# Chunked attention on TensorE as a loop of six trips, with the gate products behind it

### What does this kernel compute?

```python
B, H, S, DH = 4, 8, 576, 64            # N = B*S = 2304 tokens, D = H*DH = 512
scores = q @ k.T / sqrt(DH)
gamma = 1 - 2.0 ** (-5 - arange(H))
ret = scores * where(i >= j, gamma ** (i - j), 0)
x = (ret @ v)                          # to (2304, 512), heads side by side

logits = x @ w_gate                    # E = 8
P = exp(logits - logits.max())         # then 8 Sinkhorn rounds over rows and columns
out = sum over e of P[:, e] * (relu(x @ w1[e]) @ w2[e])
# second mixture: the same with argmax routing, one expert per token
```

### Which lines change?

TensorE's part of the attention becomes a loop of six trips of six chunks, with its semaphore waits against registers. Every chunk now has a state and a cross product (for the first chunk of a batch with a state of zeros). The chunks are taken in the order of the gate groups, so that two batches are under way at a time; VectorE keeps the state of the batch that is left in `SV`. QKV buffers are six instead of nine, and keys are transposed two chunks ahead instead of three. The first five gates stand behind the loop, each copied whole to SBUF by ScalarE, and 15 matmuls with a selection matrix (`pick`, 128x8) sum the four partial results and put tokens on partitions in one; VectorE makes one copy of the result. The sixth gate stays where it was.

```diff
+ORDER = ([(0, c) for c in range(SPLIT)] + [(1, c) for c in range(SPLIT)] +
+         [(0, c) for c in range(SPLIT, NC)] + [(2, c) for c in range(2 * SPLIT - NC)] +
+         [(1, c) for c in range(SPLIT, NC)] + [(3, c) for c in range(2 * SPLIT - NC)] +
+         [(2, c) for c in range(2 * SPLIT - NC, NC)] + [(3, c) for c in range(2 * SPLIT - NC, NC)])
...
-        GB, GATE_FREE = (1, 1, 1, 0, 1, 1), (0, 4, 8, 0, 12, 20)
+        GATES = [(g // 2, g % 2, SPLIT * g + SPLIT - 1) for g in range(NG)]
+        GBANK, LOGITS = (1, 7, 6, 2, 3), 4
...
+            def load_chunk(n):
+                if n >= RING:
+                    sp.wait_ge(s_stp, n - RING + 1)
+                sp.dma_start(QKV[n % RING][:, :, :, :], qkv[ORDER[n][0], ORDER[n][1]]).then_inc(s_qkv[n % RING], 16)
...
+            def gate_copy(g):
+
+                act.wait_ge(s_gate, g + 1)
+                nc.scalar.activation(GS[g][:, :], bank[GBANK[g]][:, 0:W], ACT.Copy).then_inc(s_gcopy, 1)
...
             def state(n):
 
-                c = n % NC
-                dve.wait_ge(s_sk, n + 3)
-                if c == 0:
-                    ins = nc.vector.tensor_copy(ST[1][:, :, :, :], SK[n % 3][:, :, 0:2, :])
+                (b, c), (b1, c1) = ORDER[n], ORDER[n + 1]
+                old, new = ST[n % 3], ST[(n + 1) % 3]
+                dve.wait_ge(s_st, n + 1)
+                if b1 == b:
+                    dve.wait_ge(s_sk, n + 2)
+                    nc.vector.tensor_tensor(new[:, :, :, :], old[:, :, :, :], SK[n % 3][:, :, 0:2, :],
+                                            ALU.add).then_inc(s_st, 1)
+                    return
+                if c1 > 0:
+                    ins = nc.vector.tensor_copy(new[:, :, :, :], SV[b1 % 2][:, :, :, :])
                 else:
...
-            def gate_sum(g, part):
...
-            def gate_tokens(g, parts):
...
+            def gate_tokens():
+
+                dve.wait_ge(s_sel, 1)
+                nc.vector.tensor_copy(LX[:, 0:(NG - 1) * TPB, 0:E],
+                                      bank[LOGITS][:, 0:(NG - 1) * TPB * E].rearrange("p (t e) -> p t e", e=E)
+                                      ).then_inc(s_lgt, 1)
...
+            def tokens_first(g):
+
+                pe.wait_ge(s_gcopy, g + 1)
+                for t in range(TPB):
+                    at = (g * TPB + t) * E
+                    last = mm(bank[LOGITS][:, at:at + E], GS[g][:, t * P:(t + 1) * P], pick, start=True, stop=True,
+                              skip_group_check=True)
+                return last
...
+            def chunk(trip, j):
+
+                n = trip * RING + j
+                for ahead in range(1, 4):
+                    pe.to_reg(n + ahead)
+                pe.wait_ge(s_id, 16)
+                pe.wait_ge(s_vd, n + 2)
+                pe.wait_ge(s_sk, n + 2)
+                state((j + 1) % RING)
+                pe.wait_ge(s_id, 16)
+                pe.wait_ge(s_qT, n + 3)
+                keys((j + 2) % RING)
+                pe.wait_ge(s_id, 16)
+                pe.wait_ge(s_pt, n + 1)
+                scores((j + 1) % RING)
+                pe.wait_ge(s_id, 16)
                 pe.wait_ge(s_x, n + 2)
...
+                pe.wait_ge(s_st, n + 1)
...
+                pe.wait_ge(s_id, 16)
+                pe.wait_ge(s_cross, n + 1)
...
-            for n in range(B * NC):
-                chunk(n)
-                for g in range(NG - 1):
-                    if n == GATES[g][2] + 1:
-                        gate(g)
-            pe.wait_ge(s_x, 1 + B * NC)
+            with pe.Fori(0, TRIPS) as trip:
+                for j in range(RING):
+                    chunk(trip, j)
+            for g in range(NG - 1):
+                gate(g)
+            pe.wait_ge(s_x, 2 + CHUNKS)
+            for g in range(NG - 1):
+                last = tokens_first(g)
+            last.then_inc(s_sel, 1)
```

More of the change, by code:

```diff
@@ L46 @@
 RING = 6
+CHUNKS = B * NC
+TRIPS = CHUNKS // RING
+SPLIT = W // C
+ORDER = ([(0, c) for c in range(SPLIT)] + [(1, c) for c in range(SPLIT)] +
+         [(0, c) for c in range(SPLIT, NC)] + [(2, c) for c in range(2 * SPLIT - NC)] +
+         [(1, c) for c in range(SPLIT, NC)] + [(3, c) for c in range(2 * SPLIT - NC)] +
+         [(2, c) for c in range(2 * SPLIT - NC, NC)] + [(3, c) for c in range(2 * SPLIT - NC, NC)])
+assert len(ORDER) == CHUNKS and SPLIT == RING
 EPS = 1e-9
@@ L78, in tables @@
     causal = (row[:, None] <= i[None, :]).astype(float)
-    attn = np.concatenate([qdecay.reshape(P, -1), cdecay.reshape(P, -1), vdecay.reshape(P, -1), causal], 1)
+    attn = np.concatenate([qdecay.reshape(P, -1), cdecay.reshape(P, -1), vdecay.reshape(P, -1), causal,
+                           np.arange(P)[:, None] % SQ == np.arange(E)[None, :]], 1)
     p = np.arange(P)
@@ L164, in build @@
         assert 4 * 6 * D <= RSTEP and a + 4 * D <= at_h
-        GS, _ = place("GS", [2 * SQ, W], F32, at_c + 3 * 4 * W)
+        GS = [place(f"GS{g}", [P, W], F32, at_w1b + g * 4 * W)[0] for g in range(NG - 1)]
         QKV = []
         a = at_xtail
-        for c in range(NC - 1):
+        for c in range(RING):
             t, a = place(f"QKV{c}", [P, 3, G, C], F32, a)
@@ L180, in w1_source @@
             return (w1raw2, Sf2) if fixed(k, 1) else (w1raw, Sf)
-        t, a = place(f"QKV{NC - 1}", [P, 3, G, C], F32, at_w1b)
-        QKV.append(t)
+        a = at_w1b
         VD, QT, SK, ST, PT, qd = [], [], [], [], [], []
@@ L197, in build @@
             ST.append(t)
+        SV = []
         for s in range(2):
@@ L203, in build @@
             qd.append(t)
+        for s in range(2):
+            t, a = place(f"SV{s}", [P, 2, 2, DH], F32, a)
+            SV.append(t)
         assert a <= at_c + 3 * 4 * W
@@ L216, in build @@
         causal = atab[:, o:o + C]
+        o += C
+        pick = atab[:, o:o + E]
+        assert o >= W
         GS_last, g_end = place("GS_last", [2 * SQ, W], F32, a - 4 * attn_tab.shape[1])
@@ L341, in build @@
         s_id, s_kT, s_sk, s_cross = sem("s_id"), sem("s_kT"), sem("s_sk"), sem("s_cross")
-        s_qkv = [sem(f"s_qkv{c}") for c in range(NC)]
+        s_qkv = [sem(f"s_qkv{c}") for c in range(RING)]
         s_qd, s_qT, s_vd = sem("s_qd"), sem("s_qT"), sem("s_vd")
@@ L353, in build @@
         s_wgz, s_wgh, s_gate, s_lgt, s_gs = (sem(f"s_{x}") for x in ("wgz", "wgh", "gate", "lgt", "gs"))
-        s_gcopy, s_gsum = sem("s_gcopy"), sem("s_gsum")
+        s_gcopy, s_sel = sem("s_gcopy"), sem("s_sel")
         s_mx, s_gmx, s_nmx, s_exp = sem("s_mx"), sem("s_gmx"), sem("s_nmx"), sem("s_exp")
@@ L375, in build @@
         SC, OB, SKB = (2, 3), (4, 5), (6, 7)
-        GB, GATE_FREE = (1, 1, 1, 0, 1, 1), (0, 4, 8, 0, 12, 20)
-        def states(n):
-            return n // NC * (NC - 1) + min(n % NC, NC - 1)
         def both(two, n=4):
@@ L402, in build @@
         w2f = w22.rearrange("e (a p) d -> e p a d", p=P)
-        GATES = ((0, 0, 5), (0, 1, 14), (1, 0, 20), (2, 0, 26), (1, 1, 29), (2, 1, 35))
+        GATES = [(g // 2, g % 2, SPLIT * g + SPLIT - 1) for g in range(NG)]
+        GBANK, LOGITS = (1, 7, 6, 2, 3), 4
         def weights_landed(p):
@@ L453, in _ @@
             sp.dma_start(atab[:, :], attn_tab).then_inc(s_atab, 16)
-            load_chunk(0, 0)
+            load_chunk(0)
             sp.dma_start(ktab[:, 0:P], keep_tab[:, 0:P]).then_inc(s_id, 16)
-            for c in range(1, NC):
-                load_chunk(0, c)
             sp.dma_start(wgraw[:, :, :], wg1.rearrange("(a p) e -> p a e", p=P)).then_inc(s_wg1, 16)
[L459 to L463, removed]
+            for n in range(1, CHUNKS):
+                load_chunk(n)
             load_w1(0, 0)
@@ L466, in _ @@
             sp.wait_ge(s_sum, 1)
-            sp.wait_ge(s_o, (B - 1) * NC + 6)
+            sp.wait_ge(s_stp, CHUNKS)
             sp.dma_start(w1raw2[:, :, :], w1v[0, 1]).then_inc(s_w1raw, 16)
@@ L556, in _, with decay_q, decay_v @@
             pool.wait_ge(s_atab, 16)
-            def decay_q(b, c, n):
-                pool.wait_ge(s_qkv[c], 16 * (b + 1))
-                nc.gpsimd.tensor_tensor(QT[n % RING][:, :, :], QKV[c][:, 0, :, :], qd[c][:, :, :],
+            def decay_q(n):
+                c = ORDER[n][1]
+                pool.wait_ge(s_qkv[n % RING], 16 * (n // RING + 1))
+                if c > 0:
+                    pool.wait_ge(s_qd, c)
+                if n >= RING:
+                    pool.wait_ge(s_o, n - RING + 1)
+                nc.gpsimd.tensor_tensor(QT[n % RING][:, :, :], QKV[n % RING][:, 0, :, :], qd[c][:, :, :],
                                         ALU.mult).then_inc(s_qT, 1)
-            def decay_v(b, c, n):
-                pool.wait_ge(s_qkv[c], 16 * (b + 1))
+            def decay_v(n):
+                c = ORDER[n][1]
                 nc.gpsimd.tensor_tensor(VD[n % RING][:, :, :, :].rearrange("p a o d -> p (a o) d"),
-                                        QKV[c][:, 2, :, :], vdecay[:, c, :].unsqueeze(2).to_broadcast([P, 4, DH]),
```

(211 more changed lines are left out.)

### What did one profiled run look like?

One profiled execution on the slowest core, in us unless ns is written; L12 is line 12 of the kernel. 1 busy time (PEld: TensorE's weight loads), 2 busy tenths in 40 slices (PEclk: granted clock), 3 DMA queues, 4 the chain that ended last, 5 costly groups with the idle time before them and its releaser, 6 DMA issues. The chain is left out here.

```text
span 1908.9 us, 33504 instructions
## 1 busy us (share of the span) xinstructions
PE 1866.7 (98%) x12142; PEld 1676.6 (88%) x12142; DVE 1198.4 (63%) x2215; ACT 660.6 (35%) x1150; POOL 1091.8 (57%) x938
## 2 busy tenths in 40 slices
PE   6789999999999999999999999999999999999997
PEld 6679989999999999999999999999999999888997
DVE  3676666665667778775565677877756565533533
ACT  3443343333334333333333433333333332323221
POOL 5756666665677667666666776666766663211111
PEclk9999999999999999999999999999999999999999
DMA  5424445555554222221221222222223223412752
GB/s 187 134 73 134 156 148 157 164 165 159 158 158 144 67 67 83 72 89 57 74 80 66 66 78 67 83 67 67 89 88 102 96 72 111 149 44 73 260 176 70
DMA packets 123151, 207.54 MB, mean 109 GB/s; under 512 B 8798, under 2 KB 58334, under 8 KB 123040
## 3 DMA queue, kind: packets, MB, share of 16 engines
q1 hardware_dynamic: 118000, 190.51, 31.0%
q0 software_dynamic: 5040, 15.51, 2.4%
HBM read 157.85 MB, written 49.19 MB: 108 GB/s over the span
## 5 line engine op out<-in xcount | busy, mean ns | idle before, releaser
L1302 DVE SCALAR_TENSOR_TENSOR acc<-pair,Pw,acc 128x512 f32<-128x512 f32 x516 | 386.1, 751 | 233.6 <-PE pair L1640 221.9
L1640 PE MATMUL pair<-W2H,HL 128*128 128x512 f32 x1152 | 450.1, 391 | 0.0
L1639 PE MATMUL pair<-W2L,HH 128*128 128x512 f32 x1152 | 450.0, 391 | 0.0
L1638 PE MATMUL pair<-W2H,HH 128*128 128x512 f32 x1152 | 449.3, 390 | 0.5 <-DVE acc L1296 0.5
L616 POOL TENSOR_TENSOR W1L<-w1raw,W1H 128x512 fp32r<-128x512 f32 (+1 forms) x190 | 192.0, 1031 | 325.3 <-ACT W1H L786 325.3
L1615 PE MATMUL pair<-XHa,W1H 128*128 128x384 f32 x960 | 322.0, 335 | 1.9 <-issue 1.5
L1617 PE MATMUL pair<-XLa,W1H 128*128 128x384 f32 x960 | 321.5, 335 | 0.0
L1619 PE MATMUL pair<-XHa,W1L 128*128 128x384 f32 x960 | 321.4, 335 | 0.0
L809 ACT ACTIVATE HH<-c 128x384 fp32r<-128x384 f32 x288 | 150.9, 526 | 488.6 <-PE pair L1640 324.2
L1640 PEld LDWEIGHTS pair<-W2H,HL 128*128 128x128 f32 x1152 | 216.2, 188 | 45.3
L1638 PEld LDWEIGHTS pair<-W2H,HH 128*128 128x128 f32 x1152 | 216.4, 188 | 43.1 <-DVE acc L1296 0.7
(11 more groups left out here) (214 smaller groups left out, 2922.7 us busy)
## 6 DMA issues: line engine op xcount, KB each, us to landing
w1raw<-in_moe_w SPq DMA_DIRECT2D x96, 512.0 KB, 4.5
w2raw<-in_moe_w SPq DMA_DIRECT2D x96, 512.0 KB, 3.7
sorted_rows<-blank SPq DMA_DIRECT2D x147, 257.0 KB, 3.9
Wa<-in_moe_w SPq DMA_DIRECT2D x7, 2048.0 KB, 8.5
Wb<-in_moe_w SPq DMA_DIRECT2D x7, 2048.0 KB, 9.6
QKV<-qkv SPq DMA_DIRECT2D x36, 384.0 KB, 3.6
nxt<-sorted_rows POOLq DMA_DIRECT2D x23, 257.0 KB, 3.0
Wa<-in_moe_w SPq DMA_DIRECT2D x4, 512.0 KB, 3.4
```

What stands on the lines that cost most here:

```text
L1302: ins = nc.vector.scalar_tensor_tensor(tile, psum, weight, tile, ALU.mult, ALU.add)
L1638: mm(dst, HH[:, h, tok], W2H[s][:, m, :], start=(m == 0), stop=False)
L1639: mm(dst, HH[:, h, tok], W2L[s][:, m, :], start=False, stop=False)
L1640: last = mm(dst, HL[:, h, tok], W2H[s][:, m, :], start=False, stop=(m == 1))
```

### How fast was the old version?

| | before |
|---|---|
| time, median of 3 runs | 1911.84 us (1911.63 to 1912.97) |
| profiled execution | 1910.71 us, span 1908.9 us |
| PE busy | 1866.7 us, 98% of the span |
| DVE, ACT, POOL busy | 1198.4, 660.6, 1091.8 us |
| PE busy from 11 to 104.8 us (the chunks) | 68.89 of 93.80 us |
| DVE, ACT, POOL busy there | 49.86, 42.76, 56.74 us |
| granted TensorE clock there | 0.96 |

### Did it help?

| | before | after |
|---|---|---|
| time, median | 1911.74 us (4 runs, 1907.99 to 1912.97) | 1896.91 us (4 runs, 1896.19 to 1897.62) |
| profiled execution | 1910.71 us, span 1908.9 us | 1896.19 us, span 1894.3 us |
| first expert product starts | 104.76 us | 92.77 us |

The account below looks back on a forecast made before the run. The prediction took TensorE, waiting for its own instructions, to set the attention stage's pace. Its terms, -13.4 us fetching, about +3 us opening-chunk products and +5.5 us selection products, summed to -4.9 us: 1907 us, between 1898 and 1920.

Parts of the forecast that it names:

- The mechanism: TensorE's attention stage: unrolled chunks wait for their own instructions; a loop body is not fetched again after its first trip, -13.4 us.
- the fetching term: TensorE's attention chunks: of 16.1 us unreleased idle time, a loop of six trips removes five sixths, -13.4 us.
- The additions: Work added on TensorE's path: about 3 us for batch-opening chunks and 5.5 us for selection matmuls behind the loop.
- the products of the opening chunks: State and cross products for the four chunks that open a batch: 5 us at most, about 3 us where they overlap.
- the selection products: Behind the loop on TensorE: 15 matmuls or 30 records at 0.18 us each, adding 5.5 us.
- The five gates: Gate matmuls moved behind TensorE's loop: the same matmuls as before, only later, so they cancel.
- The strongest ways to the other side: Two cases against the gain in TensorE's loop: costly register work, 1921 us, or a body too large to keep, 1920 us.
- register work at 0.4 us a chunk: TensorE's queue in the loop: register arithmetic and waits cost 14.4 us in all, giving 1921 us; no separate chance given.
- the milder case: Register arithmetic and waits in TensorE's loop at 0.1 us a chunk, taking 3.6 us of the gain.
- The second way: TensorE cannot keep the six-chunk body, so every trip is fetched again: all additions, no gain, 1920 us; no separate chance.

### Why the gain was three times the forecast

**The mechanism was right, and it is the main cause.** The prediction said that the unrolled chunks wait for their own instructions, and that a loop spares the fetching after its first trip. That is why the time fell by 14.8 us, and two runs show it. With TensorE's chunks written out again and the rest of the change kept, the kernel took 1922.48 us instead of 1896.91 us: the loop is worth 25.6 us. With the loop kept but its body doubled to twelve chunks, it took 1939.27 us. In the changed kernel no block of TensorE's code arrived between 26 and 86 us, the five later trips, where the chunks written out had a transfer of 16 KB about every 4 us, 23 before their last chunk ended, one to each of their 23 unreleased gaps. A later trip takes 11.7 to 12.3 us, the first, which is fetched, 15.7 us.

This agrees with the Trainium skill, "Runtime: NRT & Kernel Launch", section "Instruction fetch mechanics", which states that code comes in blocks of 16 KiB or 256 instructions and that TensorE's memory for it holds 128 KiB or 2048 instructions. A chunk has 160 matmul and weight-load records, so six have 960 and were held. Twelve have 1920, to which waits and register instructions come that the trace does not count; one trip of them brought in ten blocks of 16 KB, where 128 KiB are eight by that section, and they were not held. The same section of the Trainium skill warns that a taken branch forces a fetch where its target lies outside the current two blocks; six chunks are over three blocks, and nothing was fetched at their branches, so here the measurement decides against it for TensorE.

**The step that failed: the size of the fetching term.** The prediction added up the idle time that nothing releases, 16.1 us in the kernel before, and took five sixths, 13.4 us. The loop gave 25.6 us against the same work written out. Two things were left out.

First, such idle time is less than a stall costs. In the timeline of the kernel before, a chunk that no fetch disturbs takes 1.80 us:

```profile
64.96 0.46 PE L1573 MATMUL pair<-PT,VD 64*64 64x64 f32 x16
65.21 0.44 PE L1533 MATMUL pair<-VD,QKV 64*64 64x64 f32 x16
65.44 0.44 PE L1523 MATMUL pair<-ktab,QKV 64*64 64x64 f32 x16
65.68 0.44 PE L1546 MATMUL pair<-QT,SK 64*64 64x64 f32 x16
65.91 0.68 PE L1563 MATMUL pair<-QT,ST 64*64 64x64 f32 x16
66.76 0.46 PE L1573 MATMUL pair<-PT,VD 64*64 64x64 f32 x16 [0.17 <-PE pair L1563]
```

Thirty-six of them are 64.8 us and five gates 4.3 us (0.85 us each in the same timeline), but the stretch from 11.38 to 104.76 us was 93.4 us long: 24 us over, not 16.1 us. (The sum leaves out that an opening chunk had no cross product and was shorter; waits for ScalarE of 3.6 us count the other way, so the two about cancel.) Part of the difference is that a matmul counts as busy for about 0.22 us after its start, so a gap of the profile begins only when the last one is modelled to end; 17 gaps make that nearly 4 us, an estimate. The chunks written out show it without the clock, which was 1.00 there: their 36 times 1.85 us are 66.6 of 98.0 us, which leaves 31.4 us, beside 25.7 us of unreleased gaps. Another part is the clock, some 3 us by estimate: in the kernel before the granted clock was 0.55 of full, about the lower of the two levels (1.2 GHz of 2.4), from 11.4 to 15 us and 0.59 from 87 to 91 us, the latter behind 7 us in which TensorE was busy for 3.62 us with a fetching gap of 2.3 us among them. That the gap brought the clock down is not shown, as the first low stretch has no such gap ahead of it. In the changed kernel the chunks were at 1.00 throughout. A held loop does not rule a low stretch out, though: with the register work in it doubled, the clock was at 0.51 from 11.4 to 16 us.

Second, the gain of the loop must be taken against the same work written out, and not against the kernel before. Written out, the changed code has more instructions than the old one (products for the chunks that open a batch, waits, selection products) and took 9.5 us more than the kernel before. That the added code costs this mostly as further fetching is an inference: unreleased idle time was 25.7 us there and 16.1 us before, transfers of code 23 and 21 over the chunks.

**The additions** were forecast at 3 us for the products of the opening chunks and 5.5 us for the selection products. The selection products took 3.4 us (89.40 to 92.77 us): their records with 8 columns came every 0.11 us, not every 0.18 us as records with 128 do. The opening chunks now take the same 1.85 us as all others. A cross product takes 0.85 us and a state 0.25 us of that from start to start, so four of each come to 4.4 us, an estimate; no run left them out, so what they cost net stays open. The five gates, put down as neutral, took 3.4 us in one row behind the loop, beside 0.85 us each or 4.3 us before.

**The strongest ways to the other side** did not come about. The first was register work at 0.4 us a chunk, with 0.1 us as the milder case. A chunk of the loop takes 1.85 us, and so does one written out with waits against constants that nothing interrupts:

```profile
32.06 0.46 PE L1582 MATMUL pair<-PT,VD 64*64 64x64 f32 x16
...
33.91 0.46 PE L1582 MATMUL pair<-PT,VD 64*64 64x64 f32 x16 [0.17 <-PE pair L1575]
```

So the first copy of the register work had no visible price; it hid behind the matmuls. (Why an undisturbed chunk of the kernel before took 0.05 us less is not shown.) A second copy no longer did: the kernel took 1906.38 us, 9.5 us more. The branch back costs little as well: 0.68 us from the last product of a trip to the first of the next (37.63 to 38.31 us) instead of 0.27 us, 0.4 us a trip. The second way was a body larger than TensorE holds, priced at 1920 us; with twelve chunks it was 1939 us, since the two branches back stand 6.2 and 6.9 us, and the clock, at about half in some 29 us of the chunks, cost about 11 us by estimate.

**Where the 14.8 us are:** the first expert product starts at 92.77 instead of 104.76 us, 12.0 us sooner; a gap of 1.55 us behind its first three matmuls, unreleased too, is gone. That is 13.5 us; a wait of 0.5 us for VectorE at 116.75 us is gone as well. Between 10.73 and 92.77 us TensorE is busy for 71.0 of 82.0 us, before for 68.9 of 93.4 us: the work grew by 2 us and the idle time fell by 13.5 us.

### What carries over to other kernels?

Where TensorE runs many short matmuls straight through, compare the period of an undisturbed unit of work times the count with the length of the stage; the difference prices the stalls better than the idle time that the profile shows (24 us against 16 us here), once waits for other engines and stretches at a low clock are taken out of it. If it is the code that is late, a loop whose body is held gains it back (25.6 us for 36 chunks), while one with a body too large was worse than the code written out (1939 against 1922 us, part of it a lower clock). Keep register waits few: once they hid behind the matmuls, and a second helping cost 0.2 to 0.27 us a chunk.

### What was not expected of the hardware?

- A branch back to code that was no longer held cost far more than a fetch in line: 6.2 and 6.9 us of idle time in two gaps each, against 0.4 to 1.9 us for one gap of the code written out.
- Sequential code was not fetched fast enough for matmuls of 64 columns: 23 gaps for the 23 transfers over the chunks, 25.7 us or 1.1 us a gap, with 1.85 us of work in a chunk. With the matmuls of 384 and 512 columns of the expert steps it was: from 110 to 340 us the kernel before had ten transfers of code and no unreleased gap.
- A matmul against a 128x128 weight with only 8 columns comes every 0.11 us a record, two records each, so 15 of them cost 3.4 us for 120 columns of results.
